# Reordering loads, row moves and late sums where a long convolution hands over to two feed-forward layers

## The diff under test

The first halves of groups 4 and 5 are loaded behind the rest of groups 3 and 4; GpSimd issues its row moves before its last four weight pieces; the first pass of half 2 is split around the last inverse step; four late sums fall in round 1 (steps 1, 2, 6, 15) and two in round 2 (2, 7), with their gates at listed steps, and 8 unrolled rounds become 7. Round 2 takes its `split_x2` in the place it has in later rounds, and ScalarE squares its step 0.

```diff
-    STATIC = (HALVES - ROUND_0) // 2
+    STATIC = 7
+    SUM_AT = {(1, 1): 16, (1, 2): 17, (1, 6): 18, (1, 15): 19, (2, 2): 20, (2, 7): 21,
+              **{(i, 7 + 4 * n): 16 + 2 * i + n for i in range(3, STATIC + 1) for n in range(2)}}
+    GATE_AT = {(1, 1): 16, (1, 2): 17, (1, 8): 18, (2, 2): 19, (2, 4): 20, (2, 8): 21,
+               **{(i, 8 + 4 * n): 16 + 2 * i + n for i in range(3, STATIC + 1) for n in range(2)}}
...
-    def after_short(i):
-        return isinstance(i, int) and i in (1, 2)
+    def short_behind(i):
+        return isinstance(i, int) and i == 1
     def square_by_act(i, s):
-        return s in (0, 8, 12) and not (s == 0 and after_short(i))
+        return s in (0, 8, 12) and not (s == 0 and short_behind(i))
-    def late_halves(i, s, later):
-        if not isinstance(i, int) or not 1 <= i <= STATIC:
-            return []
-        if i == 1:
-            later = 0
-        return [ROUND_0 + 2 * (i - 1) + n for n in range(2) if ((1, 2) if i == 1 else (7, 11))[n] == s - later]
+    def late_half(at, i, s):
+        return [at[i, s]] if isinstance(i, int) and (i, s) in at else []
...
-        for q in range(3, 5):
-            load_group(sp, q)
+        load_group(sp, 3)
+        load_first_half(sp, 4)
+        load_group(sp, 4)
+        load_first_half(sp, 5)
...
         move_rows(sp, 1, K_STEPS - 1, 0, half_1_loaded[1])
-        load_first_half(sp, 4)
         stored(sp, K_STEPS)
         load_rows(sp, 2, 1, slice(early_rows[0].stop, R), half_1_loaded[2])
-        load_first_half(sp, 5)
...
-        for n in range(2 * len(pieces), 24):
-            rest_of_piece(n)
         pool.wait_ge(g_copied, K_STEPS - 1)
         for i in range(2):
             move_rows(pool, 1, K_STEPS - DIRECT, i, moved_by_pool)
+        for n in range(2 * len(pieces), 24):
+            rest_of_piece(n)
...
-            for h in {K_STEPS: (0, 1), K_STEPS + 1: (2,)}.get(k, ()):
-                first_pass(pe, h)
+            if k == K_STEPS:
+                first_pass(pe, 0).then_inc(first_passed, 1)
+                first_pass(pe, 1).then_inc(first_passed, 1)
+            if k == K_STEPS + 1:
+                first_pass(pe, 2, range(GN // 2))
...
+        half_pass(2, 0, range(GN // 2, GN)).then_inc(first_passed, 1)
         for h in (3, 5, 4):
-            first_pass(pe, h)
+            first_pass(pe, h).then_inc(first_passed, 1)
```

More of the change, by code:

```diff
@@ L61, in feed_forward @@
     LAG = 3
-    STATIC = (HALVES - ROUND_0) // 2
+    STATIC = 7
[3 more added lines that the diff above has]
+               **{(i, 8 + 4 * n): 16 + 2 * i + n for i in range(3, STATIC + 1) for n in range(2)}}
+    assert sorted(SUM_AT.values()) == sorted(GATE_AT.values()) == list(range(ROUND_0, HALVES))
     DRAIN = PAIRS * (NT - 1) - 1
@@ L77, in feed_forward @@
     acc = [ps[:, 4 + k, :] for k in range(2)]
-    first_pass, sum_half, gate_half, load_group, last_done, gated, w_hi_ready, w_lo_ready, alpha_loaded = last_stage
+    first_pass, sum_half, gate_half, load_group, load_first_half, last_done, gated, w_hi_ready, w_lo_ready, alpha_loaded = last_stage
     PIECES = 24
@@ L237, in one_round @@
                         second_product(1, (s - LAG - 3) // 2 % PAIRS, pair_width(l2)).then_inc(g2_used, 1)
-                for m in late_halves(i, s, 0):
+                for m in late_half(SUM_AT, i, s):
                     sum_half(pe, m)
@@ L336, in one_round @@
                     l1, l2 = l1_pair(i, s - 1), l2_pair(i, s)
-                    if s == 1 and after_short(i):
+                    if s == 1 and short_behind(i):
                         split_x2(i)
@@ L346, in one_round @@
                         nc.scalar.copy(w_hi[3][:], w_raw[3]).then_inc(w3_hi_ready, 1)
-                    if s == 1 and (not isinstance(i, int) or 1 <= i < NT) and not after_short(i):
+                    if s == 1 and (not isinstance(i, int) or 1 <= i < NT) and not short_behind(i):
                         split_x2(i)
@@ L428, in one_round @@
                         gate_half(dve, s // 2 + 4)
-                    for m in late_halves(i, s, 1):
+                    for m in late_half(GATE_AT, i, s):
                         gate_half(dve, m)
@@ L447, in one_round @@
                         activate_g2(DRAIN, DRAIN % PAIRS)
-                    if s == 1 and (not isinstance(i, int) or 1 <= i <= NT) and not after_short(i):
+                    if s == 1 and (not isinstance(i, int) or 1 <= i <= NT) and not short_behind(i):
                         split_x2(i)
@@ L830, in tensor_program, with half_pass @@
                 filter_spectra(k + 2)
+        half_pass(2, 0, range(GN // 2, GN)).then_inc(first_passed, 1)
         for h in (3, 5, 4):
-            first_pass(pe, h)
+            first_pass(pe, h).then_inc(first_passed, 1)
     def half_bank(h):
         return 2 + h if h < 2 * EARLY_GROUPS else 6 + h % 2
-    def half_pass(h, half):
+    def half_pass(h, half, residues=range(GN)):
         q, blk = h // 2, h % 2
-        for n in range(GN):
+        for n in residues:
             last = nc.tensor.matmul(ps[:, half_bank(h), P * n:P * (n + 1)],
@@ L845, in half_pass, with first_pass @@
         return last
-    def first_pass(pe, h):
+    def first_pass(pe, h, residues=range(GN)):
         if h == 0:
@@ L856, in first_pass @@
             pe.wait_ge(g_copied, K_STEPS - half_bank(h) % 2)
-        half_pass(h, 0).then_inc(first_passed, 1)
+        return half_pass(h, 0, residues)
     def sum_half(pe, h):
@@ L1056, in long_convolution @@
     programs = sync_program, tensor_program, scalar_program, vector_program, gpsimd_program
-    return programs, (first_pass, sum_half, gate_half, load_group, last_done, gated, w_hi_ready, w_lo_ready, alpha_loaded)
+    return programs, (first_pass, sum_half, gate_half, load_group, load_first_half, last_done, gated, w_hi_ready, w_lo_ready, alpha_loaded)
 def token_order(S):
```

## What the kernel has to compute

```python
u = x * v                                        # 12480 x 128
h_filt = (np.maximum(pos_emb @ w1, 0) @ w2) * window
y = irfft(rfft(u, 2 * S) * rfft(h_filt, 2 * S))[:S]
x1 = x * y                                       # gated convolution
g = np.maximum(x1 @ moe_w_in, 0) ** 2            # 128 -> 2048
x2 = g @ moe_w_out                               # 2048 -> 128
h = x2 @ moe2_w_in
out = (np.maximum(h, 0) + alpha * np.minimum(h, 0)) @ moe2_w_out
```

## The kernel as it stood

| what | value |
|---|---|
| time, median of 3 runs | 1385.48 us (1385.04 to 1386.36) |
| the profiled execution's own time | 1383.66 us |
| its span | 1381.8 us |
| TensorE busy | 1368.9 us (99%) |
| VectorE busy | 1118.5 us (81%) |
| ScalarE busy | 1122.3 us (81%) |
| GpSimd busy | 180.0 us (13%) |
| mean granted TensorE clock | 0.999 |
| TensorE matmuls stand still before sum 0 | at 254.28 us |
| round 1 begins | at 289.89 us |
| round 2 begins | at 325.46 us |
| products behind late `g_lo` begin | at 305.40 and 332.89 us |

### Its profile

How to read it: one execution, slowest core, us unless ns; L and a number is a source line. 1 busy time by engine, 2 the same in 40 slices (tenths; PEclk the granted TensorE clock), 3 DMA queues, 4 the chain that set the end, 5 groups by cost and what they waited for, 6 DMA issues and landing times.

```text
span 1381.8 us, 19839 instructions
## 1 busy us (share of the span) xinstructions
PE 1368.9 (99%) x6879; PEld 1155.9 (84%) x6879; DVE 1118.5 (81%) x1399; ACT 1122.3 (81%) x1504; POOL 180.0 (13%) x202
## 2 busy tenths in 40 slices
PE   9999999899999999999999999999999999999998
PEld 8988888898888888888888888888888888888887
DVE  6888889468778878887888788887888878888888
ACT  3778888258778877887888888888888888888887
POOL 4547888410000000000000000000000000000000
PEclk9999999999999999999999999999999999999999
DMA  8538897520010110000000000000000000000000
GB/s 268 176 118 255 275 284 222 171 90 1 28 32 1 31 32 13 27 0 9 8 8 8 0 9 8 8 0 8 9 8 8 0 8 9 8 8 0 9 9 15
DMA packets 53587, 75.35 MB, mean 55 GB/s; under 512 B 5357, under 2 KB 37587, under 8 KB 53507
## 3 DMA queue, kind: packets, MB, share of 16 engines
q1 hardware_dynamic: 46995, 64.24, 14.8%
q10 hardware_dynamic: 6384, 9.99, 2.4%
q0 software_dynamic: 128, 0.02, 0.0%
HBM read 54.93 MB, written 19.23 MB: 54 GB/s over the span
## 4 chain that ended last, share of the span: by engine, by line
PE 94%; DVE 2%; ACT 2%; DMA 1%; issue 1%; SPq 0%; POOL 0%; ACTq 0%; DVEq 0%
PE ps L188 13%; PE ps L190 13%; PE ps L189 13%; PE ps L203 12%; PE ps L205 12%; PE ps L204 12%; PE ps L758 5%; PE ps L795 3%; PE ps L874 3%; PE ps L773 3%; PE ps L781 2%; PE ps L766 1%; PE ps L741 1%; DVE stage L398 1%; PE ps L842 1%
## 5 line engine op out<-in xcount | busy, mean ns | idle before, releaser
L412 DVE TENSOR_TENSOR g_lo<-stage,g_hi 128x1024 fp32r<-128x1024 f32 (+2 forms) x199 | 238.2, 1197 | 165.3 <-ACT g_hi L313 164.7
L188 PE MATMUL ps<-x_hi,w_hi 128*128 128x512 f32 (+2 forms) x800 | 310.7, 388 | 0.5 <-DVE x_lo L382 0.3
L203 PE MATMUL ps<-g_hi,w_hi 128*128 128x512 f32 (+2 forms) x800 | 309.1, 386 | 2.0 <-DVE g_lo L444 1.4
L190 PE MATMUL ps<-x_lo,w_hi 128*128 128x512 f32 (+2 forms) x800 | 307.7, 385 | 0.0
L189 PE MATMUL ps<-x_hi,w_lo 128*128 128x512 f32 (+2 forms) x800 | 307.6, 385 | 0.0
L205 PE MATMUL ps<-g_lo,w_hi 128*128 128x512 f32 (+2 forms) x800 | 307.5, 384 | 0.0
L204 PE MATMUL ps<-g_hi,w_lo 128*128 128x512 f32 (+2 forms) x800 | 307.4, 384 | 0.0
L322 ACT ACTIVATE relu<-ps 128x1024 f32<-128x1024 f32 (+2 forms) x200 | 201.6, 1008 | 111.2 <-PE ps L190 108.4
L398 DVE SCALAR_TENSOR_TENSOR stage<-stage,alpha_sb 128x512 f32<-128x512 f32 (+2 forms) x400 | 276.2, 732 | 0.4 <-ACT stage L355 0.2
L355 ACT ACTIVATE stage<-ps,sign_sb 128x512 f32<-128x512 f32 (+2 forms) x400 | 250.9, 672 | 2.3 <-PE ps L190 1.0
L444 DVE TENSOR_TENSOR g_lo<-g,g_hi 128x1024 fp32r<-128x1024 f32 (+2 forms) x200 | 239.0, 1195 | 12.9 <-ACT g_hi L343 12.8
(11 more groups left out here) (68 smaller groups left out, 1217.8 us busy)
## 6 DMA issues: line engine op xcount, KB each, us to landing
g_dram<-work SPq DMA_DIRECT2D x49, 256.0 KB, 3.5
work<-dft_back SPq DMA_DIRECT2D x66, 128.0 KB, 3.2
gt<-g_dram SPq DMA_DIRECT2D x10, 784.0 KB
gt<-x_seq SPq DMA_DIRECT2D x32, 196.0 KB
work<-v_seq SPq DMA_DIRECT2D x32, 196.0 KB
work<-dft_forward SPq DMA_DIRECT2D x49, 128.0 KB, 3.4
x<-x_gate ACTq DMA_DIRECT2D x16, 390.0 KB, 4.6
out_t<-x SPq DMA_DIRECT2D x23, 256.0 KB, 2.0
```

Source lines behind the costliest of these rows:

```text
L188: nc.tensor.matmul(into[:, c, :t], w_hi[k][:, at], x_hi[layer][:, :t], start=True, stop=False)
L190: last = nc.tensor.matmul(into[:, c, :t], w_hi[k][:, at], x_lo[layer][:, :t], start=False, stop=True)
L203: nc.tensor.matmul(acc[layer][:, :t], w_hi[k][:, at], hi[:, c], start=first, stop=False)
L412: nc.vector.tensor_tensor(lo[:, :, :t], g2[at][:, :, :t], hi[:, :, :t].bitcast(FP32), ALU.subtract).then_inc(g2_lo_ready, 1)
```

## Forecast, written ahead of the run

The prediction took TensorE to bound the kernel almost everywhere, busy 1368.9 of 1381.8 us. Its terms: 1385.5 - 1.7 (filled waits) + 0.2 (gates) = 1384.0 us, range 1381.9 to 1386.0 us.

## On the chip

Change in run time: -0.15%.

| what | before | after |
|---|---|---|
| median of 20 runs each | 1385.41 us (1383.47 to 1387.48) | 1383.29 us (1380.90 to 1386.93) |
| ratio | | 0.9985, 95% interval 0.9979 to 0.9991 |
| span of the profiled execution | 1381.8 us | 1379.1 us |
| TensorE busy | 1368.9 us | 1367.8 us |
| first layer matmul of TensorE starts | 259.50 us | 259.42 us |

The kernel became faster by 0.15%, 2.1 us of the median. The span of the profiled executions is shorter by 2.7 us, and of that 0.08 us had been gained when the layers began: the stretch from the first layer matmul to the last went from 1119.03 to 1116.37 us, by 2.66 us.

The account below looks back on a forecast made before the run.

Parts of the forecast that it names:

- The three filled waits: Rounds 1 and 2: moved sums fill two TensorE waits for g_lo and one for x_lo, 1.4 + 0.3 = 1.7 us.
- The length of a sum: Late sums moved into rounds 1 and 2: each takes about 0.9 us.
- The gates give back a few tenths: Rounds 1 and 2: gates, 0.56 us each on VectorE with little slack, could cost a few tenths; 0.2 us in the sum.
- Nothing from the hand-over: Hand-over: TensorE's 3.84 us wait for rows moved from SBUF stays; gain 0 to 0.3 us.
- SyncE's backlog of issues: Hand-over: SyncE issues without pause from 245.79 us, swallowing the at most 0.2 us earlier start of the last inverse step.
- The half clock stays: After the hand-over wait: clock still 0.50 at 255.50 us, stretching 32 matmuls to 5.47 us.
- The way to slower: Rounds 1 and 2: four gates delay g_lo by 0.56 us each, nothing filled, 1387.7 us; slower by over 0.2%: 0.04.

Follow-up runs that it names:

- the hand-over part alone: Kernel before with only the changed loads of groups 3 to 5, GpSimd's earlier row moves and the split first pass; 1385.41 us, ratio 0.9999.

## Review

### Why the prediction held, and where its steps were off

The cause of the gain is the places of the late sums. In the kernel before, TensorE stood three times in rounds 1 and 2, twice for the low part of g and once for the low part of x1, most likely because the second layer of round 1 has only the 256 tokens of round 0, which leaves TensorE little work between two results of ScalarE and VectorE (the matmul ahead of each of the three waits has 256 columns, but this reason was argued, not tried). Three sums of the convolution's last stage, whose data had landed by then, now run in exactly these gaps. With only the sums, their gates, the 7 unrolled rounds and the order of round 2 changed, the kernel took 1383.46 us against 1385.57 us, ratio 0.9984 (0.9975 to 0.9993), all of the change's 0.9985; with the hand-over part alone it took 1385.41 us, ratio 0.9999.

- **Total: right.** Forecast was 1384.0 us, a change of 0.1%; it became 1383.29 us, 0.15%, within 0.2% and inside the range of 1381.9 to 1386.0 us.
- **The three filled waits: right in mechanism, too small in size.** The prediction counted the idle time that the profile shows before the three matmuls, 1.4 + 0.3 = 1.7 us. The stretch of the layers became 2.66 us shorter with the whole change, 2.49 us without the hand-over part. The mis-sized term is the price of one wait: by the starts of the matmuls the three gaps cost 0.79, 0.59 and 1.11 us, 2.49 us in all, as part of each gap hides under the modelled end of the matmul before it and the pipeline starts again 0.11 us slower. With only one sum moved into the 0.53 us gap, the stretch fell by 0.76 us. With 2.49 us in place of 1.7 us the forecast would have been 1385.5 - 2.5 + 0.2 = 1383.2 us.
- **The length of a sum: wrong, without effect.** The prediction took 0.9 us for a late sum. It is 1.70 us from the start of its 16 matmuls to the product behind it, since a late sum makes both of its passes at once. It is moved, not added, and even the larger one only had to be longer than the gap, so the total didn't suffer.
- **The gates give back a few tenths: wrong.** The 0.2 us set aside for VectorE were not lost: the stretch without the hand-over part fell by the full price of the three gaps, and TensorE has no wait in rounds 1 and 2 after the change. A sum ahead of a product gives VectorE 1.70 us and a gate takes 0.56 us of it, which would explain it.
- **Nothing from the hand-over: right in size, wrong in reason.** The first layer matmul started 0.08 us earlier, and the rows for sum 0 came some 0.3 us sooner on average, at the edge of the forecast 0 to 0.3 us. The prediction blamed SyncE's backlog of issues. But in the kernel after SyncE issued these rows 0.5 us later, counted from the last inverse step, and sum 0 did not come later. What holds the rows up is the large load issued just ahead of them: with the 392 KB load of group 3's first half issued behind the row moves, the time from the last inverse step to sum 0 fell from 8.41 to 6.09 us, of which 0.5 us was the earlier issue and 1.8 us the way from issue to sum 0. Whether they wait in SyncE's queue or for the DMA engines stays open, as GpSimd's moves, from another queue, also landed 1.2 us sooner. The loads that the change moved were already behind these rows, so moving them could not take this wait away.
- **The half clock stays: right.** TensorE fell to 0.50 of its clock at the hand-over in both kernels, and the 32 matmuls behind the wait took 5.46 us after as against 5.47 us before.
- **The way to slower, gates that push `g_lo` back on a nearly full VectorE,** did not occur.

Round 2's other order (split of x2 later, first square on ScalarE) isn't the cause either: alone it gave a ratio of 0.9999 and only turned the 0.84 us wait into one of 0.71 us for the low part of x2; without it, the moved sums still removed every wait in the two rounds (ratio 0.9978, whose interval overlaps that of the whole change). Which of the three hand-over edits brings the rows their 0.3 us stays open, as does whether it is more than scatter.

### What to carry to other kernels

When the bounding engine is 99% busy, list its few remaining waits and look for independent work that can be moved to stand right before each one; moved work costs nothing where it came from, and it only has to be longer than the gap. Price such a gap by the starts of the instructions around it against the usual spacing, not by the idle time printed beside it. For a wait on a small transfer, ask what large transfer was issued ahead of it, and whether that one can go behind without being late itself.

### What the runs showed of the hardware

A short wait of TensorE cost 0.26 or 0.27 us more than its printed idle time, whether the idle time was 0.33, 0.53 or 0.84 us. The Trainium skill, page "TensorE: Matmul & The Clock Gate", section "Step-by-step: what each phase is for", says that in a stream the draining of one matmul overlaps the filling of the next, and that a matmul by itself can't hide its drain. The 0.34 us instead of 0.23 us to the second matmul after a wait may be latency of that kind, which a stream hides; no run here separates the parts.

The stretch at half clock around the hand-over did not follow the length of the wait. In the profiles of before (3.84 us waited), after (3.11 us) and the kernel with group 3's load moved (1.51 us), the full-speed time lost, summed over one-microsecond stretches, was 1.7 us, a spell of about 3.4 us. In the other five kernels (waits of 3.25 to 4.11 us) it was twice that. The eight differ in what TensorE did when the clock fell: in the three with the short spell the 32 matmuls had begun 0.6 to 1.0 us earlier, and in the five with the long one TensorE still stood. One stretch of the kernel before, then one of the kernel with the late sums alone, where the matmuls began at 255.07 us:

```profile
254.00:255.00 1.00, 0.72 (x6) 0.72 (x7) 0.00 (x0) 0.00 (x0) 0.00 (x0) 0.94 0.66 203
```

```profile
253.00:254.00 1.00, 0.00 (x0) 0.00 (x0) 0.00 (x0) 0.00 (x0) 0.00 (x0) 0.50 0.75 247
```

Two of the kernel with round 2's new order alone:

```profile
258.00:259.00 1.00, 1.00 (x7) 1.00 (x6) 0.36 (x1) 0.00 (x0) 0.00 (x0) 0.50 0.86 176
...
261.00:262.00 1.00, 1.00 (x7) 1.00 (x6) 0.19 (x2) 0.00 (x0) 0.00 (x0) 0.50 0.76 115
```

That kernel and the kernel before are the same up to round 2, and still one lost 1.7 us and the other 3.4 us. So one profiled span can differ from another by some 1.7 us for a reason that the change doesn't give, nearly as much as this change brings. A wait of only 1.51 us before sum 0, with group 3's load moved, did not keep the clock up either; in that kernel it read:

```profile
254.00:255.00 1.00, 1.00 (x7) 1.00 (x7) 0.36 (x1) 0.41 (x1) 0.00 (x0) 0.50 0.55 147
```
